# Value products of an attention head in one stretch of 384-column products

## The edit

The value products of a head take three query tiles at once (384 columns), so a head's six query tiles are two groups, and each of the six key tiles is one product per group. All twelve stand in one stretch in the next head's third step, before that step's scores. The transposed probabilities therefore live in three larger buffers, and the copies write them with a stride. The hash of the next head's q and k is one step later, and so are its mask and the eviction of x. The order of query tiles in x changes with the grouping, and so do the places of x and of the row factors.

```diff
-                probsT = [sb(f"probsT{i}", [P, QT, P]) for i in range(4)]
+                pT_late = sb("pT_late", [P, QT, TH * P])
+                pT_early = [None, sb("pT_early1", [P, QT, TH * P])]
+                pT_early[0] = sb("pT_early0", [P, QT, TH * P])
...
             def place_x(i, par):
                 blocks = xT[par * D:(par + 1) * D, :, :, :, :].bitcast(F32).rearrange(
-                    "p c (q b g) l n -> p (c q) g b (l n)", q=NB, b=BLOCKS)
+                    "p c (q g b) l n -> p (c q) g (b l n)", q=NB, b=BLOCKS)
                 where = bass.ds((i & (CD - 1)) * NB + ((i >> 2) & (NB - 1)), 1)
                 for g in range(2):
-                    sp.dma_start(blocks[:, where, g, :, :], x_st[par][g * D:(g + 1) * D, :, :, :].bitcast(F32).rearrange(
-                        "p (o b) l n -> p o b (l n)", o=1)).then_inc(x_out[par], 16)
+                    sp.dma_start(blocks[:, where, g, :], x_st[par][g * D:(g + 1) * D, :, :, :].bitcast(F32).rearrange(
+                        "p (o b) l n -> p o (b l n)", o=1)).then_inc(x_out[par], 16)
...
             def load_scale(par):
                 for g in range(2):
-                    sp.dma_start(scale_row[g * D:(g + 1) * D, 0:S - 1],
-                                 inv_dram[par:par + 1, g:g + S - 1].to_broadcast([D, S - 1])).then_inc(scale_in, 16)
+                    sp.dma_start(scale_row[g * D:(g + 1) * D, 0:S - TH],
+                                 inv_dram[par:par + 1, TH * g:TH * g + S - TH].to_broadcast([D, S - TH])).then_inc(scale_in, 16)
...
-                        hold(sp, attended, BLOCKS * m)
+                        hold(sp, attended, m)
                         load_v(m + 1, 1 - par)
...
+            sp.wait_ge(qk_turned, 2 * HEADS)
...
-            def attend(i, par, b, part):
-
-                n = STEPS * i + QT * par + 2 * b
-                if part == 0:
-                    pe.wait_ge(pT_lo_half, n + 2)
-                    pe.wait_ge(pT_hi_half, n + 2)
-                    if b == 0:
-                        pe.wait_ge(v_in[par], 16 * (i + 1))
-                        pe.wait_ge(x_raw_made, START + 2 * i + par)
-                for t in range(part * TH, (part + 1) * TH):
-                    for g in range(2):
-                        mm = pe.matmul(ps_o[g * D:(g + 1) * D, b * P:(b + 1) * P], v_raw[par][:, t, :],
-                                       probsT[(QT * par + 2 * b + g) % 4][:, t, :], start=(t == 0), stop=(t == QT - 1))
-                if part == 1:
+            def attend(i, par, tiles):
+
+                m = 2 * i + par
+                if tiles[0] == 0:
+                    pe.wait_ge(pT_lo_half, QT * (m + 1))
+                    pe.wait_ge(pT_hi_half, QT * (m + 1))
+                    pe.wait_ge(v_in[par], 16 * (i + 1))
+                    pe.wait_ge(x_raw_made, START + m)
+                for t in tiles:
+                    for g, probs_of in enumerate((pT_early[par], pT_late)):
+                        mm = pe.matmul(ps_o[g * D:(g + 1) * D, 0:HALF], v_raw[par][:, t, :], probs_of[:, t, :],
+                                       start=(t == 0), stop=(t == QT - 1))
+                if tiles[-1] == QT - 1:
                     mm.then_inc(attended, 1)
 
             def step(i, c):
 
                 par, cc = c // QT, c % QT
-                here, ahead = there(i, c), there(i + 1, 0)
+                ahead, past = there(i + 1, 0), there(i, c - QT)
                 before = (i, 0) if par else (i - 1, 1)
-                past = there(i, c - QT)
-                if cc == 0 and ahead:
+                if cc == 1 and ahead:
                     turn_qk(i + 1, par, 0)
-                if cc == 2 and past:
-                    attend(*before, 2, 0)
-                    attend(*before, 2, 1)
-                if cc == 5 and here:
-                    attend(i, par, 1, 0)
                 if there(i, c - 1):
                     turn_probs(*at(i, c - 1), first=isinstance(i, int) and STEPS * i + c == 1)
-                if cc == 0 and past:
-                    attend(*before, 1, 1)
-                if cc == 3 and here:
-                    attend(i, par, 0, 0)
-                    attend(i, par, 0, 1)
+                if cc == 2 and past:
+                    attend(*before, range(QT))
                 if there(i, c + 2):
                     scores(*at(i, c + 2))
                 if cc == 3 and ahead:
                     turn_qk(i + 1, par, 1)
-                if cc == 4 and ahead:
+                if cc == 5 and ahead:
                     hash_qk(i + 1, par)
...
             mlp_up(0, 0)
-            step(PAIRS, 2)
+            attend(PAIRS - 1, 1, range(QT))
             mlp_up(0, 1)
...
-                act.activation(probsT[c % 4][:, TH:QT, :].rearrange("p t n -> p (t n)"), ps_t[1][:, 0:HALF],
-                               ACT.Copy).then_inc(pT_hi_half, 1)
+                target = pT_early[c // QT] if c % QT < TH else pT_late
+                act.activation(target[:, TH:QT, c % TH * P:(c % TH + 1) * P],
+                               ps_t[1][:, 0:HALF].rearrange("p (t n) -> p t n", t=TH), ACT.Copy).then_inc(pT_hi_half, 1)
 
             def evict_x(i, par):
-                act.wait_ge(attended, BLOCKS * (2 * i + par + 1))
+                act.wait_ge(attended, 2 * i + par + 1)
                 act.wait_ge(x_lo_made, START + 2 * i + par - 1)
                 act.activation(x_raw[par][:], ps_o[:, 0:HALF], ACT.Copy).then_inc(x_raw_made, 1)
...
-                if cc == 2 and there(i, c - QT):
+                if cc == 3 and there(i, c - QT):
                     evict_x(*((i, 0) if par else (i - 1, 1)))
...
-                dve.tensor_copy(probsT[c % 4][:, 0:TH, :].rearrange("p t n -> p (t n)"),
-                                ps_t[0][:, 0:HALF]).then_inc(pT_lo_half, 1)
...
-                if c % QT == 5 and there(i + 1, 0):
-                    mask_rows(i + 1, c // QT)
+                if c == 0 and there(i, c - QT) and there(i, c):
+                    mask_rows(i, 1)
+                if c == QT and there(i + 1, 0):
+                    mask_rows(i + 1, 0)
...
-                factors = scale_row[:].rearrange("q (p b g) -> q b p g", b=BLOCKS, g=2)[:, :, :, 0]
+                factors = scale_row[:].rearrange("q (p k b) -> q k b p", b=BLOCKS, k=2)[:, 0, :, :]
```

More of the change, by code:

```diff
@@ L90, in fused_kernel @@
                 sb = sbuf(stage_a)
-                q_mask = [sb(f"q_mask{i}", [P, S], F32R) for i in range(2)]
-                k_mask = [sb(f"k_mask{i}", [P, S], F32R) for i in range(2)]
-                q_cross = [sb(f"q_cross{i}", [P, S], F32R) for i in range(2)]
+                pT_late = sb("pT_late", [P, QT, TH * P])
+                pT_early = [None, sb("pT_early1", [P, QT, TH * P])]
                 x_raw = [sb(f"x_raw{i}", [P, HALF]) for i in range(2)]
@@ L97, in fused_kernel @@
                 row_inv = sb("row_inv", [P, STEPS])
-                k_cross = [sb(f"k_cross{i}", [P, S], F32R) for i in range(2)]
                 v_raw = [sb(f"v_raw{i}", [P, QT, D]) for i in range(2)]
+                pT_early[0] = sb("pT_early0", [P, QT, TH * P])
                 probs = [sb(f"probs{i}", [P, S]) for i in range(2)]
-                probsT = [sb(f"probsT{i}", [P, QT, P]) for i in range(4)]
                 qkT = sb("qkT", [P, S])
@@ L104, in fused_kernel @@
                 mask_st = sb("mask_st", [P, HALF])
-                qk_raw = [sb(f"qk_raw{i}", [P, QT, P]) for i in range(2)]
                 win_raw = [sb(f"win_raw{i}", [P, CD, P]) for i in range(2)]
@@ L115, in fused_kernel @@
                 sum_eps = sb("sum_eps", [P, STEPS])
+                q_mask = [sb(f"q_mask{i}", [P, S], F32R) for i in range(2)]
+                k_mask = [sb(f"k_mask{i}", [P, S], F32R) for i in range(2)]
+                q_cross = [sb(f"q_cross{i}", [P, S], F32R) for i in range(2)]
+                k_cross = [sb(f"k_cross{i}", [P, S], F32R) for i in range(2)]
+                qk_raw = [sb(f"qk_raw{i}", [P, QT, P]) for i in range(2)]
                 tri = sb("tri", [P, P])
@@ L903, in mlp_step @@
                     if f == 0:
-                        step(PAIRS, 2)
+                        evict_x(PAIRS - 1, 1)
                     if f == 3:
@@ L1047, in copy_probs @@
                 dve.wait_ge(p_turned, 2 * (STEPS * i + c) + 1)
-                dve.tensor_copy(probsT[c % 4][:, 0:TH, :].rearrange("p t n -> p (t n)"),
-                                ps_t[0][:, 0:HALF]).then_inc(pT_lo_half, 1)
+                target = pT_early[c // QT] if c % QT < TH else pT_late
+                dve.tensor_copy(target[:, 0:TH, c % TH * P:(c % TH + 1) * P],
+                                ps_t[0][:, 0:HALF].rearrange("p (t n) -> p t n", t=TH)).then_inc(pT_lo_half, 1)
             def step(i, c):
@@ L1105, in _ @@
             step(PAIRS, 1)
-            dve.wait_ge(attended, BLOCKS * HEADS)
+            dve.wait_ge(attended, HEADS)
             def from_hidden(g, f):
```

## What the kernel has to compute

```python
# attention, per head (16 heads, S = 768, D = 64)
mask = q_bucket[:, :, :, None] == k_bucket[:, :, None, :]      # 6 hash bits of q @ proj, k @ proj
scores = np.where(mask, scale * np.matmul(q, k.transpose(0, 1, 3, 2)), -1000000000.0)
attn = np.exp(scores - np.max(scores, axis=-1, keepdims=True))
attn = attn / (np.sum(attn, axis=-1, keepdims=True) + 1e-09)
x = np.matmul(attn, v)                                         # then heads side by side: 1536 x 512
# MLP, d_ff = 2048
h = x @ w_in
g = (a0 + a1*h + a2*h**2 + a3*h**3) / (1 + |b0|*|h| + |b1|*h**2 + 1e-6)
x = g @ w_out
# 8 experts, top 1: relu(x @ w1[e]) @ w2[e], weighted
```

## The kernel as it stood

| what | value |
|---|---|
| time, median of 3 runs | 815.45 us (813.78 to 815.61) |
| profiled execution | 813.4 us, span 811.4 us |
| PE / PEld busy | 782.8 us (96%) / 676.2 us (83%) |
| DVE / ACT / POOL busy | 660.4 us (81%) / 590.2 us (73%) / 348.1 us (43%) |
| chain that ended last | PE 91%, DVE 4% |

### Profiler output for the unedited kernel

One profiled execution on the slowest core, in us unless ns is written; L12 is line 12 of the kernel. 1 busy time (PEld: TensorE's weight loads), 2 busy tenths in 40 slices (PEclk: granted clock), 3 DMA queues, 4 the chain that ended last, 5 costly groups with the idle time before them and its releaser, 6 DMA issues.

```text
span 811.4 us, 16548 instructions
## 1 busy us (share of the span) xinstructions
PE 782.8 (96%) x5050; PEld 676.2 (83%) x5050; DVE 660.4 (81%) x1101; ACT 590.2 (73%) x1046; POOL 348.1 (43%) x319
## 2 busy tenths in 40 slices
PE   8999999999999999999999999987999999999995
PEld 6888888888888888999999999966888888888884
DVE  5777777777775999987787877757999999999972
ACT  4666766766766888866776776642898898988873
POOL 5366466465463322222222222212357665575452
PEclk9999999999999999999999999997999999999999
DMA  5667687788754320100000010055781113416940
GB/s 129 138 147 170 151 178 166 134 185 174 146 126 120 96 79 14 40 1 1 13 26 0 0 39 0 0 192 175 257 296 53 35 43 141 143 45 231 360 126 1
DMA packets 75236, 88.64 MB, mean 109 GB/s; under 512 B 34355, under 2 KB 51459, under 8 KB 75204
## 3 DMA queue, kind: packets, MB, share of 16 engines
q1 hardware_dynamic: 72004, 80.11, 37.2%
q0 software_dynamic: 3040, 8.13, 3.2%
q10 hardware_dynamic: 160, 0.00, 0.0%
HBM read 108.82 MB, written 8.18 MB: 144 GB/s over the span
## 4 chain that ended last, share of the span: by engine, by line
PE 91%; DVE 4%; issue 1%; ACT 1%; POOL 1%; DMA 1%; DVEq 0%; POOLq 0%
PE ps_s L585 17%; PE ps_t L753 13%; PE ps_s L730 13%; PE ps_t L603 10%; PE ps_o L512 9%; PE ps_t L498 8%; PE ps_o L603 5%; PE ps_s L483 4%; PE ps_s L485 4%; PE ps_s L739 2%; PE ps_p L461 2%; PE ps_p L468 1%; DVE mask_st L1017 1%; PE ps_o L717 1%; PE ps_p L644 1%
## 5 line engine op out<-in xcount | busy, mean ns | idle before, releaser
L1463 POOL TENSOR_TENSOR g_lo<-num_b,g_hi 128x384 fp32r<-128x384 f32 x64 | 65.6, 1025 | 207.2 <-ACT g_hi L876 119.7
L585 PE MATMUL ps_s<-xT,win_hi 128*128 (+1 forms) x512 | 132.7, 340 | 0.0
L1022 DVE TENSOR_REDUCE row_max<-ps_s 128x1 f32<-128x768 f32 x96 | 91.0, 947 | 45.0 <-PE ps_s L485 44.9
L1299 DVE TENSOR_TENSOR w_lo<-w_raw,w_hi 128x1024 fp32r<-128x1024 f32 x76 | 125.1, 1702 | 2.3 <-ACT w_hi L933 0.5
L797 ACT ACTIVATE probs<-ps_s,exp_bias,exp_scale 128x768 f32<-128x768 f32 x96 | 95.4, 994 | 9.1 <-DVE exp_bias L1034 8.9
L585 PEld LDWEIGHTS ps_s<-xT,win_hi 128*128 128x128 f32 x512 | 92.4, 188 | 3.7 <-issue 0.3
L803 ACT ACTIVATE probsT<-ps_t 128x384 f32<-128x384 f32 x96 | 47.4, 493 | 60.3 <-PE ps_t L498 60.3
L585 PE MATMUL ps_s<-xT,win_lo 128*128 (+1 forms) x256 | 86.1, 337 | 0.0
L498 PE MATMUL ps_t<-ident,probs 128*128 128x128 f32 x576 | 80.3, 276 | 0.9 <-DVE probsT L1048 0.9
L512 PE MATMUL ps_o<-probsT,v_raw 128*64 128x128 f32 x1152 | 76.3, 277 | 1.9 <-DVE probsT L1048 1.9
L933 ACT ACTIVATE w_hi<-w_raw 128x1024 fp32r<-128x1024 f32 x76 | 76.7, 1062 | 1.8 <-DMA w_raw<-in_moe_w_dram 1.6
(11 more groups left out here) (210 smaller groups left out, 1982.9 us busy)
## 6 DMA issues: line engine op xcount, KB each, us to landing
w_raw<-in_moe_w_dram SPq DMA_DIRECT2D x152, 512.0 KB
xT<-x_st SPq DMA_DIRECT2D x32, 192.0 KB, 4.0
scale_row<-row_inverse_scratch SPq DMA_DIRECT2D x32, 191.8 KB, 3.6
win_raw<-in_moe_w_in_dram SPq DMA_DIRECT2D x16, 256.0 KB, 4.1
x_sb<-in_moe_w_out_dram SPq DMA_DIRECT2D x16, 256.0 KB, 2.7
qk_raw<-in_q_dram SPq DMA_DIRECT2D x16, 192.0 KB, 3.3
qk_raw<-in_k_dram SPq DMA_DIRECT2D x16, 192.0 KB, 4.1
v_raw<-in_v_dram SPq DMA_DIRECT2D x16, 192.0 KB, 3.2
```

The lines of the kernel that those rows point to most:

```text
L585: mm = pe.matmul(h_bank[f % 4], a[w], xT[:, c, blocks, l, :], start=(c == 0 and n == 0), stop=(c == CD - 1 and n == 2))
L1022: dve.tensor_reduce(row_max[:, c:c + 1], ps_s[c % 2][:, :, 0:HALF], AX.XY, ALU.max).then_inc(maxed, 1)
L1299: dve.tensor_tensor(w1_lo[par][:, c, :], w1_raw[:, c, :], w1_hi[par][:, c, :].bitcast(F32), ALU.subtract).then_inc(w1_lo_made, 1)
```

## Forecast, written ahead of the run

It took TensorE and VectorE as both nearly full in attention, each able to starve the other. Growth of 0.5 us a head (15 heads by 8 us), about 1.5 us gained first, some 1 us more last: 822 us, between 813 and 830.

## Measured

| what | before | after |
|---|---|---|
| time, median | 815.18 us (813.78 to 815.61, 4 runs) | 826.05 us (824.82 to 826.88, 4 runs) |
| profiled execution, its span | 813.4 us, 811.4 us | 826.88 us, 824.8 us |
| first product of the MLP starts | 256.3 us | 264.8 us |
| last up-product of the MLP starts | 530.4 us | 541.4 us |
| PE / DVE / ACT busy | 782.8 / 660.4 / 590.2 us | 784.4 / 658.2 / 586.1 us |

The account below looks back on a forecast made before the run.

Parts of the forecast that it names:

- The main cause: Attention: value products in one 4.13 us stretch leave VectorE idle 4.16 us a head, against 3.44 us before.
- The estimate of the gap: VectorE around the stretch: 0.8 + 4.13 + 1.01 = 5.94 us, of which 4.16 us idle.
- The term that was too small: Growth of a head in attention: 0.5 us taken, 0.7 us if VectorE never waits elsewhere; 15 heads by 8 us.
- its mechanism: Attention: VectorE idles through the stretch; some of its work may still fall into it, so a head grows 0.5 us.
- Its two other terms: First head, without a stretch, gains about 1.5 us; last head's products at the MLP's start cost some 1 us more.
- The saving: TensorE's value products as 24 of 384 columns, not 72 of 128: 0.3 to 0.4 us less a head, 5 to 6 in all.
- The price of 0.172 us an instruction: Value products priced like the hash product, whose four 384-column instructions take 0.69 us: 4.13 us a head.
- The other side: If copies and maxima overlap the stretch and TensorE stays the limit: about 809 us; faster by over 0.3% had chance 0.16.

## Looking back

### Why the prediction was right

**What held.** The prediction gave 822 us, between 813 and 830, and slower; measured were 826.05 us, 10.9 us more than before. The main cause is the one it named: a head's value products stand in one of its six steps. TensorE keeps only two query tiles of scores in store, so VectorE is done early in that step and waits 3.84 us, more than the 3.44 us that it waited in a whole head before, and the other steps have no slack in which to win this back. A head went from 15.15 to 15.93 us, and VectorE's waits before its maxima and copies from 55.0 to 67.4 us in all.

**How far this is shown.** With 0.4 us taken from each of VectorE's maxima (half the keys left out), a head of the kernel before still takes 15.15 us, and the kernel gains 2.4 us, mostly ahead of the second head. The kernel with the stretch (and ScalarE's order mended) falls from 15.6 to 15.03 us a head and gains 10.5 us. So VectorE's time counts only once the products are together. But of the five steps beside the stretch only one got shorter by it, by 0.4 us: that VectorE is the slower engine in all of them is not shown, and in four TensorE or ScalarE need nearly as long. A second kernel moved VectorE's mask into the stretch's step and also spread TensorE's hash and transposes anew; with the stretch as long as before it took 813.6 instead of 821.1 us, 15.08 us a head. What the mask alone gave was not measured.

**The estimate of the gap.** The prediction had 0.8 us from VectorE's maximum to the stretch, 4.13 us of stretch and 1.01 us from the first score product to the next maximum, 5.94 us in all. The trace has 0.68, 4.02 and 1.01 us, 5.71 us. So the idle time was 3.84 us instead of 4.16 us.

**The term that was too small.** The prediction took 0.5 us a head and called 0.7 us the growth if VectorE never waits in the other steps; measured were 0.78 us. VectorE waited there 0.35 us more in every head, and 0.15 us in some. The 0.35 us comes from ScalarE, which, after 3.87 idle us during the stretch, evicted x and made its high part ahead of the exponential that TensorE's next scores wait for. With these two moved ahead the kernel took 821.1 us, 4.9 us less, and a head 15.6 us: 0.45 us more than before, about the 0.5 us of the prediction. So its mechanism was right in size too, and what it lacked was ScalarE's pile of work. Its two other terms also fit the trace: the second head's first maximum comes 1.9 us earlier (1.5 forecast), and from the last maximum to the end of the last value products it takes 0.8 us more (1 forecast). With 0.78 us in place of 0.5 us its sum gives 15 x 0.78 - 1.5 + 1 = 11.2 us, against 10.9 measured.

**The saving was of the right size for the wrong reason.** The prediction saved 0.3 to 0.4 us a head by products of 384 columns. TensorE's products do cost 4.02 us against some 4.4 to 4.5, but with 128-column products in the same stretch the kernel took 826.6 us, 0.5 us more and within the spread of the runs. The gain is that of one place instead of four. The price of 0.172 us an instruction, taken from the hash, hid a condition as well: the hash's two products also go to different halves of the output partitions. With all products of one half ahead of those of the other, an instruction cost 0.32 us and the kernel took 867.2 us.

**What the prediction left out, and where luck helped.** Besides ScalarE's pile (4.9 us), it did not price the later hash, which is worth 3.4 us in this kernel: with the hash, the first transposes of q and k and the mask put back into their old steps the time rose to 829.4 us. That the two unpriced effects pull opposite ways and nearly cancel was luck.

**The length of the stretch is not the point.** The prediction spoke of one stretch that VectorE can't bridge. Spread over three neighbouring steps, the same products took 825.9 us, with waits of 1.78, 1.15 and 1.15 us in place of one of 3.84. What seems to count is which steps the work stands in and what the other engines have to do in them.

**The other side.** The prediction allowed for 809 us if TensorE stayed the limit. No kernel with all its work came there. The best, with the mask in the stretch's step, ScalarE's order mended and the transposes of q and k and the hash in other steps, took 813.57 us, 0.9988 times the kernel before (0.9978 to 0.9998): it pays the change back and little more.

### What to carry to other kernels

When engines pass work to each other through two buffers, add up their times step by step, not each engine's total: work gathered in one step leaves another engine idle there, and the idle time is lost if the rest has no slack. Cutting that work over neighbouring steps did not help here. "A step lasts as long as its busier engine" is a rough guide only: it promised 0.8 to 1.1 us a head for the shorter maximum, and 0.57 us came. Look first at what the other engines could do in the step where they idle: moving ScalarE's eviction and high part alone gave 4.9 us. Check that no DMA hangs on what is moved: with the reciprocal moved too, and GpSimd's order changed, TensorE came to wait for the masks, and the kernel took 823.5 us, where without these two it took 813.6. Where a product fills only half of the output partitions, let products of the two halves take turns.

### What the runs showed of the hardware

Two fp32 products with 64 weight columns each, for output partitions 0 to 63 and 64 to 127, run side by side if the products of the two halves alternate: a pair of instructions with 384 columns every 0.32 us, while instructions of one half alone also take 0.32 us each, and twelve of them 4.02 us. The Trainium skill, page "TensorE: Matmul & The Clock Gate", section "Why this matters for your kernels", says that products that fill few of the output partitions (small M) run concurrently when the output of each starts at partitions of its own column group, and gives a gain of 2.38 for three tiles of M = 32. The trace agrees for two groups of 64: 24 instructions took 4.02 us in turns and 6.65 us with the halves one after the other, where they overlapped only at the border. The gain hangs on the order of issue.

Three products of 128 columns take as long as one of 384 inside a stretch (0.11 us a pair against 0.32 us), and what a split costs is the start of a place, by my estimate from 1.46 us against 12 x 0.11 us about 0.15 us. The granted clock stood at its upper level, 2.4 GHz (1.00 in the rows by stretch), through attention in both kernels, though VectorE, ScalarE and TensorE took turns in waiting.
